# Clustered attention, mixture of experts and gated MLP in one kernel: a reordered ramp, earlier row numbers, one rounding shared by two engines

### What is the reference?

```python
# attention, 2 batches x 8 heads, 768 rows, head size 64, 16 clusters
q_assign = np.argmax(np.einsum('bhsd,hcd->bhsc', q_n, c_n), axis=-1)   # q_n, k_n, c_n are normed
k_assign = np.argmax(np.einsum('bhsd,hcd->bhsc', k_n, c_n), axis=-1)
mask = q_assign[:, :, :, None] == k_assign[:, :, None, :]
scores = np.where(mask, scale * q @ k.transpose(0, 1, 3, 2), -1e9)
x = softmax(scores) @ v                                                # rows of 8 x 64
# mixture of 8 experts, each row goes to one of them
expert_idx = np.argmax(x @ w_gate, axis=1)
out[mask] = gate_w[mask, None] * (np.maximum(x[mask] @ w1[e], 0.0) @ w2[e])   # w1 512x1024, w2 1024x512
# gated MLP, w_in 512x2048, w_out 2048x512
h = x @ w_in
g = h * np.tanh(np.log1p(np.exp(h)))
return g @ w_out
```

### What does the change do?

- Ramp, ScalarE: the table load (L710) moves from before the loop over the heads to behind the first `sim_lo` copy.
- Ramp, VectorE: the subtraction that forms `q0[0]` moves ahead of the two operations that take the turned centroids from PSUM. TensorE has 5 filling transposes there instead of 9.
- Ramp, GpSimd: for head 2, the subtraction into `q0` waits for `nat_m` 2, that is for VectorE's second `sim_hot`.
- Row numbers: VectorE computes them ahead of `split_x(1, 1)` instead of behind it. `gate_now` moves to another place in memory.
- Second MLP: VectorE rounds the middle third of the first tile of `x2_hi`, ScalarE the other two. ScalarE rounds three chunks of `w_out` instead of four ahead of that, one instead of two behind it, and one in each of the steps 0 to 3 instead of one in each of the steps 1 and 2. It waits for `xt_ready` instead of `y_saved`.

```diff
--- before.py
+++ after.py
@@ -95,6 +95,7 @@
         slot_gate = sb("slot_gate", [P, COLS])
         slot_row = sb("slot_row", [P, COLS], I32)
         early = sb("early", [P, 1], I32)
+        gate_now = sb("gate_now", [P, 1])
         NT = T // 2 * P
 
 
@@ -185,7 +186,6 @@
         ps_t = [psum(me, f"ps_t{i}", [P, 512]) for i in range(2)]
         ps_x = psum(me, "ps_x", [P, 512])
         ps_y = psum(me, "ps_y", [P, 512])
-        gate_now = mb("gate_now", [P, 1])
         xt_hi = mb("xt_hi", [P, KC, P], F32R)
         xt_lo = mb("xt_lo", [P, KC, P], F32R)
         rt = ExitStack()
@@ -350,6 +350,7 @@
         gathered = [sem(f"gathered{i}") for i in range(NTT)]
         tr_done = sem("tr_done")
         x2h_done = sem("x2h_done")
+        x2h_mine = sem("x2h_mine")
         x2_ready = sem("x2_ready")
         in_done = sem("in_done")
         u_min = sem("u_min")
@@ -540,6 +541,8 @@
                 nc.gpsimd.tensor_tensor(k1[b][:], zkq[m % 2][:], zero, ALU.add).then_inc(hi_done, 1)
                 pool.wait_ge(hi_done, m - 1)
                 nc.gpsimd.tensor_tensor(k0[b][0:D, :], zkq[m % 2][0:D, :], k1[b][0:D, :].bitcast(F32), ALU.subtract)
+                if m == 2:
+                    pool.wait_ge(nat_m, 2)
                 nc.gpsimd.tensor_tensor(q0[b][D:2 * D, :], zkq[m % 2][D:2 * D, :], k1[b][D:2 * D, :].bitcast(F32),
                                         ALU.subtract).then_inc(lo_done, 1)
                 pool.wait_ge(lo_done, m - 1)
@@ -707,7 +710,6 @@
             nc.scalar.copy(q1[0][0:D, :], stage[0:D, STAGES - 1, 0:S]).then_inc(zero_hi, 1)
             act.wait_ge(kq_loaded[1], 16)
             nc.scalar.copy(k1[1][:], zkq[1][:]).then_inc(hi_first, 1)
-            nc.scalar.preload_act_table_set("natural_log_exp_and_others")
 
             def q_mask(n):
 
@@ -784,6 +786,8 @@
                     exps(i, range(T // 2))
                 if i + 2 < NH:
                     sim_low(i + 2)
+                if i == -2:
+                    nc.scalar.preload_act_table_set("natural_log_exp_and_others")
                 if 0 <= i < NH:
                     exps(i, range(T // 2, T))
                 if i == NH - 2:
@@ -829,17 +833,17 @@
             high(E - 1, 1, expert(E - 1), lambda c: last_chunk(0, c))
             high(E, 0, lambda c: last_chunk(0, c), lambda c: last_chunk(1, c))
             w_out = lambda c: last_chunk(1, c)
-            EARLY = KC
+            EARLY = KC - 1
 
             act.wait_ge(rows_ready, 1)
             done_blocks = act.value_load(early[0:1, 0:1], min_val=E, max_val=SLOTS)
             act.wait_ge(block_stored, done_blocks + 1)
             for row in range(TT):
                 act.dma_start(x[:, row, 0:DM + 1], y_rows[row * P:(row + 1) * P, 0:DM + 1]).then_inc(gathered[row], 16)
+            total = act.value_load(table[0:1, E:E + 1], min_val=1, max_val=BLOCKS - 2)
             high(E + 1, 1, w_out, None, range(EARLY))
-            total = act.value_load(table[0:1, E:E + 1], min_val=1, max_val=BLOCKS - 2)
             act.wait_ge(x_loaded, total * 16 + 16)
-            act.wait_ge(y_saved, total)
+            act.wait_ge(xt_ready, total + 1)
 
             def x2_high(n, a):
 
@@ -859,11 +863,11 @@
                         act.wait_ge(g_used, old + 1 - old // FC2)
                 nc.scalar.copy(g_hi[s % GATES][:], t_g[:]).then_inc(gh_made, 1)
 
-            for a in range(TT):
+            for a in (0, 2):
                 x2_high(0, a)
 
             nc.scalar.preload_act_table_set("natural_log_exp_and_others")
-            high(E + 1, 1, w_out, None, range(EARLY, EARLY + 2))
+            high(E + 1, 1, w_out, None, (EARLY,))
 
             for s in range(STEPS):
                 n, f = s // FC2, s % FC2
@@ -871,8 +875,8 @@
                 nc.scalar.activation(t_u[:], t_u[:], ACT.Exp).then_inc(u_exp, 1)
                 if turned_at(n, f) is not None:
                     x2_high(n + 1, turned_at(n, f))
-                if s >= 1 and s + EARLY + 1 < CHUNKS:
-                    high(E + 1, 1, w_out, None, (s + EARLY + 1,))
+                if s + KC < CHUNKS:
+                    high(E + 1, 1, w_out, None, (s + KC,))
 
                 act.wait_ge(w_made, s + 1)
                 nc.scalar.activation(t_seed[s % 2][:], t_w[s % 2][:], ACT.Ln, bias=two[:]).then_inc(ln_made, 1)
@@ -912,14 +916,14 @@
             nc.vector.reciprocal(cst[:, 6:7], cst[:, 5:6]).then_inc(cen_chain, 1)
             dve.wait_ge(cen_chain, 6)
             nc.vector.tensor_scalar(cen_n[:], cen[:], cst[:, 6:7], None, ALU.mult).then_inc(cen_chain, 1)
+            dve.wait_ge(zero_hi, 1)
+            nc.vector.tensor_tensor(q0[0][D:2 * D, :], zkq[0][D:2 * D, :], k1[0][D:2 * D, :].bitcast(F32),
+                                    ALU.subtract).then_inc(zero_lo, 1)
             dve.wait_ge(cen_t, 1)
             nc.vector.tensor_copy(cc[:, 0, :], ps_s[:, 0, 0:P]).then_inc(cen_chain, 1)
             dve.wait_ge(cen_chain, 8)
             nc.vector.tensor_tensor(cc[:, 1, :], ps_s[:, 0, 0:P], cc[:, 0, :].bitcast(F32),
                                     ALU.subtract).then_inc(cen_ready, 1)
-            dve.wait_ge(zero_hi, 1)
-            nc.vector.tensor_tensor(q0[0][D:2 * D, :], zkq[0][D:2 * D, :], k1[0][D:2 * D, :].bitcast(F32),
-                                    ALU.subtract).then_inc(zero_lo, 1)
             nc.vector.tensor_tensor(k0[0][0:D, :], zkq[0][0:D, :], k1[0][0:D, :].bitcast(F32),
                                     ALU.subtract).then_inc(lo_first, 1)
 
@@ -1207,42 +1211,6 @@
             step(nc.vector.tensor_tensor(begun[:], last(col_no[:, 0:COLS], E), mid(table_f[:, 0:E], COLS), ALU.is_ge))
             step(nc.vector.tensor_tensor(begun[:], begun[:], mid(gap[:], COLS), ALU.mult))
 
...
-            split_x(1, 1)
             step(nc.vector.tensor_reduce(gap_min[:], begun[:], AX.X, ALU.min))
             step(nc.vector.tensor_tensor(row_f[:], gap_min[:], edges[:, 0:COLS], ALU.add))
             nc.vector.tensor_scalar_min(slot_no[:], col_no[:], float(SLOTS - 1))
@@ -1251,6 +1219,42 @@
             step(nc.vector.reduce_sum(early_f[:], is_early[:], AX.X))
             nc.vector.tensor_scalar_max(early[:], early_f[:], float(E)).then_inc(rows_ready, 1)
 
...
+            split_x(1, 1)
             dve.wait_ge(gate_full, 1)
             step(nc.vector.tensor_copy(slot_gate[:], ps_w[1][:, 1, 0:COLS]))
             step(nc.vector.tensor_tensor(slot_gate[:], ps_w[1][:, 1, COLS:2 * COLS], slot_gate[:], ALU.add))
@@ -1260,7 +1264,12 @@
 
 
             def x2_low(n, a):
-                dve.wait_ge(x2h_done, n * TT + a + 1)
+                if n > 0:
+                    dve.wait_ge(x2h_done, n * TT + a)
+                elif a == 1:
+                    dve.wait_ge(x2h_mine, 1)
+                else:
+                    dve.wait_ge(x2h_done, a // 2 + 1)
                 nc.vector.tensor_tensor(x2_lo[n % 2][:, :, a * P:(a + 1) * P],
                                         ps_turn[a if n == 0 else 0][:].rearrange("p (c n) -> p c n", c=KC),
                                         x2_hi[n % 2][:, :, a * P:(a + 1) * P].bitcast(F32),
@@ -1295,6 +1304,10 @@
                     dve.wait_ge(acc_full, n * TT + a + 1)
                     nc.vector.tensor_copy(x[:, n * TT + a, 0:DM], ps_acc[a][:]).then_inc(acc_saved, 1)
 
+            dve.wait_ge(xt_ready, total + 1)
+            dve.wait_ge(tr_done, 2)
+            nc.vector.tensor_copy(x2_hi[0][:, :, P:2 * P],
+                                  ps_turn[1][:].rearrange("p (c n) -> p c n", c=KC)).then_inc(x2h_mine, 1)
             for a in range(TT):
                 x2_low(0, a)
 
@@ -1596,7 +1609,7 @@
             keep_busy(27, ps_o[:, 0, :])
             pe.wait_ge(cen_chain, 7)
             nc.tensor.transpose(ps_s[:, 0, 0:P], cen_n[:].rearrange("p a d -> p (a d)"), ident[:]).then_inc(cen_t, 1)
-            keep_busy(9, ps_o[:, 0, :])
+            keep_busy(5, ps_o[:, 0, :])
             pe.wait_ge(cen_ready, 2)
             pe.wait_ge(consts, 1)
             for i in range(-2, NH + 1):
@@ -1712,7 +1725,9 @@
             def up2(s):
                 n, f = s // FC2, s % FC2
                 if f == 0:
-                    pe.wait_ge(x2h_done, (n + 1) * TT)
+                    pe.wait_ge(x2h_done, (n + 1) * TT - 1)
+                    if n == 0:
+                        pe.wait_ge(x2h_mine, 1)
                 if s >= 4:
 
                     pe.wait_ge(in_free, s - 3)
```

More of the change, by code:

```diff
@@ L1208, in _ @@
             step(nc.vector.tensor_tensor(begun[:], begun[:], mid(gap[:], COLS), ALU.mult))
+            step(nc.vector.tensor_reduce(gap_min[:], begun[:], AX.X, ALU.min))
+            step(nc.vector.tensor_tensor(row_f[:], gap_min[:], edges[:, 0:COLS], ALU.add))
+            nc.vector.tensor_scalar_min(slot_no[:], col_no[:], float(SLOTS - 1))
+            nc.vector.tensor_copy(slot_row[:], row_f[:])
+            step(nc.vector.tensor_scalar(is_early[:], row_f[:], float(TT * P), None, ALU.is_lt))
```

(2 more changed lines are left out.)

### What did one profiled run look like?

One profiled execution on the slowest core, in us unless ns is written; L12 is line 12 of the kernel. 1 busy time (PEld: TensorE's weight loads), 2 busy tenths in 40 slices (PEclk: granted clock), 3 DMA queues, 4 the chain that ended last, 5 costly groups with the idle time before them and its releaser, 6 DMA issues. The chain is left out here.

```text
span 812.1 us, 12021 instructions
## 1 busy us (share of the span) xinstructions
PE 792.7 (98%) x4075; PEld 644.4 (79%) x4076; DVE 569.8 (70%) x1057; ACT 340.5 (42%) x511; POOL 403.2 (50%) x299
## 2 busy tenths in 40 slices
PE   7999999999999999999999999999999999999996
PEld 7777777776777768788888888788998998998994
DVE  6676667667676677445454454489988899889884
ACT  4343434344343432234443232265654554554452
POOL 3463456556660004899998777355324223322422
PEclk9999999999999998999999999999999999999999
DMA  6433433333521023878887667360000000100101
GB/s 167 116 78 98 128 107 104 85 105 90 133 45 30 20 105 98 271 249 249 276 256 237 216 205 251 105 193 2 0 1 27 14 1 0 40 1 1 40 1 39
DMA packets 51568, 84.94 MB, mean 105 GB/s; under 512 B 17088, under 2 KB 23232, under 8 KB 51520
## 3 DMA queue, kind: packets, MB, share of 16 engines
q1 hardware_dynamic: 33184, 37.20, 15.9%
q10 hardware_dynamic: 15856, 39.00, 15.3%
q0 software_dynamic: 2480, 8.13, 2.9%
HBM read 60.51 MB, written 10.49 MB: 87 GB/s over the span
## 5 line engine op out<-in xcount | busy, mean ns | idle before, releaser
L627 POOL TENSOR_TENSOR w_lo<-stage,w_hi 128x1024 fp32r<-128x1024 f32 x71 | 169.4, 2416 | 62.1 <-ACT w_hi L821 32.4
L686 POOL TENSOR_TENSOR g_lo<-t_g,g_hi 128x384 fp32r<-128x384 f32 x64 | 69.3, 1083 | 179.5 <-ACT g_hi L860 179.5
L1365 PE MATMUL ps_o<-probs,v 128*65 128x384 f32 x384 | 139.9, 486 | 0.0
L821 ACT CAST w_hi<-stage 128x1024 fp32r<-128x1024 f32 x70 | 73.0, 1050 | 148.8 <-POOL w_lo L627 66.8
L752 ACT ACTIVATE probs<-ps_s 128x768 f32<-128x768 f32 x96 | 77.8, 810 | 121.0 <-PE ps_s L1354 121.0
L968 DVE TENSOR_REDUCE row_max<-ps_w 128x1 f32<-128x768 f32 x92 | 87.7, 955 | 42.5 <-PE ps_w L1426 42.2
L1726 PE MATMUL ps_in<-x_hi,w_hi 128*128 128x384 f32 x256 | 84.5, 338 | 1.7 <-ACT x_hi L849 1.7
L1726 PE MATMUL ps_in<-x_lo,w_hi 128*128 128x384 f32 x256 | 84.5, 338 | 0.0
L1726 PE MATMUL ps_in<-x_hi,w_lo 128*128 128x384 f32 x256 | 84.3, 337 | 0.0
L1365 PEld LDWEIGHTS ps_o<-probs,v 128*65 128x65 f32 x384 | 50.2, 137 | 38.7 <-issue 35.8
L1742 PE MATMUL ps_acc<-w_hi,g_hi 128*128 128x512 f32 x192 | 77.3, 402 | 1.2 <-ACT g_hi L860 0.7
(11 more groups left out here) (250 smaller groups left out, 1663.2 us busy)
## 6 DMA issues: line engine op xcount, KB each, us to landing
stage<-in_moe_w_dram ACTq DMA_DIRECT2D x56, 512.0 KB, 4.3
zkq<-in_kq_dram SPq DMA_DIRECT2D x16, 384.0 KB, 3.5
q<-k SPq DMA_DIRECT2D x30, 192.0 KB, 3.4
x_in<-xb SPq DMA_DIRECT2D x17, 256.0 KB, 4.0
y_rows<-y_sb SPq DMA_DIRECT2D x16, 256.5 KB, 4.5
stage<-in_moe_w_dram SPq DMA_DIRECT2D x8, 512.0 KB, 4.6
stage<-in_moe_w_in_dram ACTq DMA_DIRECT2D x8, 512.0 KB, 4.3
stage<-in_moe_w_out_dram ACTq DMA_DIRECT2D x8, 512.0 KB, 4.3
```

What stands on the lines that cost most here:

```text
L627: nc.gpsimd.tensor_tensor(w_lo[par][:, c, :], stage[:, c % STAGES, :], w_hi[par][:, c, :].bitcast(F32), ALU.subtract).then_inc(w_ready, 1)
L686: nc.gpsimd.tensor_tensor(g_lo[s % GATES][:], t_g[:], g_hi[s % GATES][:].bitcast(F32), ALU.subtract).then_inc(g_ready, 1)
L821: nc.scalar.copy(w_hi[par][:, c, :], stage[:, c % STAGES, :]).then_inc(w_hi_done, 1)
L1365: ins = nc.tensor.matmul(ps_o[0:D + 1, a, 0:HALF], v1[h % 3][:, j, 0:D + 1], probs[j % 2][:, a * HALF:(a + 1) * HALF], start=(j == 0), sto ...
```

### How fast was the old version?

| | before |
|---|---|
| median of 3 runs (lowest to highest) | 814.4 us (814.35 to 815.12) |
| profiled execution: own time, span | 813.86 us, 812.1 us |
| TensorE busy | 792.7 us (98%) |
| VectorE / ScalarE / GpSimd busy | 70% / 42% / 50% |
| granted TensorE clock, mean over the span | 0.992 |
| granted TensorE clock, 20 to 22 us and 22 to 24 us | 0.59 and 0.56 |
| first attention score (L1351) starts | 25.06 us |
| first `sim_lo` copy of ScalarE (L736) | 11.07 us, takes 0.32 us |
| VectorE's row number steps (L1246 to L1252) | 323.96 to 325.63 us |
| first block: TensorE starts (L1646), VectorE's first relu (L1230) | 323.38 us, 328.43 us after 2.50 us idle |
| second MLP: transposes (L1709) start, step 0 (L1726) starts | 525.42 us, 528.59 us |

### What did the forecast say?

TensorE, busy for 98% of the span, was taken as the bound, with time won only where it idles or burns filling transposes. Ramp 1.0, first block 1.1 and second MLP 0.4 sum to 2.5 us: 811.9 us, between 810.4 and 813.4.

### What happened to the run time?

Change in run time: -0.62%.

The changed kernel takes 809.92 us (median of 6 runs, 808.6 to 810.14), the kernel before 814.56 us beside it (6 runs, 814.31 to 815.39). The ratio is 0.9938 with a 95% interval of 0.9926 to 0.9951: faster by 4.6 us.

What follows compares the result with a forecast made beforehand.

Steps and rivals of the forecast that it cites:

- The ramp, put at 1.0 us: Ramp before the first score: VectorE's chain 1.9 us ahead, but TensorE's 14 filling transposes move only 0.7; taken as 1.0 us.
- side case, a clock that is not lowered: Ramp: if the clock is not lowered during the 14 transposes, it gives up to 1.9 us, time 811.0 us.
- The row numbers, put at 1.1 us: First expert block: 1.67 us of work fits VectorE's 2.57 us wait; TensorE's 0.99 us relu wait goes; 1.1 us.
- The second MLP, put at 0.4 us: Second MLP's start: roundings shared by two engines could end 0.8 us earlier; VectorE leaves its loop late, so 0.4 us.
- The rival, a slower kernel by two stretches of half clock on real work: Clock halves over real scores: two 3.2 us stretches cost about 3.2 us, 815.1 us; chance of slower 0.05.

### Why was the prediction wrong?

The forecast was 811.9 us in 810.4 to 813.4; measured were 809.92. The direction was right and the size was not: 4.6 us instead of 2.5. Two steps failed: a term was missing (a tile moved in memory, put at nothing), and the ramp's gain was held down by a limit that wasn't there.

**What made the kernel faster.** Two things. First the ramp before the first attention score: 2.47 us shorter in the profiled pair (25.06 to 22.59 us). With the ramp's part undone alone the ratio to the kernel before is 0.9964 instead of 0.9938, about 2.1 us of 814.6 (the intervals of the two ratios just touch). Second the move of one small tile, `gate_now`, in memory: by itself it gives a ratio of 0.9976, about 2.0 us (1.0 to 3.0), and shows as 1.4 to 1.5 us in the expert blocks. The earlier row numbers added 0.3 us in the profiled pair, the shared rounding of the second MLP nothing that could be measured.

**The placement, put at nothing.** The prediction had no term for the move of `gate_now`, one line of the diff. It shifts the weights of experts 1, 3, 5 and 7 by 32 bytes, and their blocks then take 12.29 us instead of 12.51. This appeared when the tile was moved alone, was not there when weights and activations were shifted together, and came back when the activations were shifted instead of the weights. With these 1.5 to 2.0 us in the sum the forecast would have been 809.9 to 810.4 us, so this is the largest part of the miss.

**The ramp, put at 1.0 us.** In the ramp VectorE works up to a step that caps the row maxima (`row_cap`), and TensorE then turns the result. The prediction had VectorE's chain 1.9 us ahead, but took TensorE's 14 filling transposes (3.19 us at the lowered clock) for what sets the turn, and moved them by 0.7 us only. The chain moved by 2.3 us (the capping step ended at 20.66 instead of 22.95), of which 1.1 come from the table load and the order, where 0.7 had been put. The failed step is the limit. In the changed kernel the clock was full, the 14 transposes took 1.69 us and were done at 20.99 us, and the turn began at 21.08, right behind VectorE's last step (21.03). With GpSimd's new wait taken away alone the transposes were done at 21.20 us, and the turn still waited for VectorE until 22.48. Even in the kernel before the turn waited 0.18 us for VectorE. The same ramp in an execution at full clock (the kernel before with 32 bytes put ahead of its weights) had its first score at 25.02 instead of 25.06 us, so the slow transposes had cost next to nothing. A duration that the clock had doubled was taken as a property of the work. The prediction's side case, a clock that is not lowered, named up to 1.9 us for the ramp and 811.0 us; it is what happened, and it was short too.

From 25.02 us at full clock, the first score starts at 23.98 with all of the ramp's part but GpSimd's wait, and at 22.59 with the wait: 1.0 us comes from the table load and the order together (they were not tried apart) and 1.4 us from the collision of VectorE and GpSimd. That GpSimd's subtraction stretched the capping step from 0.17 to 1.32 us was read rightly. These 1.4 us are shown for the first score only: without the wait the whole kernel took 810.33 us, 0.4 more than with it, which is within the noise.

**The old ramp was unsteady, which was not seen.** In five profiled executions with the old ramp the clock was lowered in it for 0, 3.4, 6.8, 10.2 and 10.2 us, and the first score started between 24.72 and 27.74 us. In the three with the new order of table load and low parts it was not lowered, and the score started at 22.59, 22.61 and (without GpSimd's wait) 23.98 us. So part of the gain is likely that the new ramp loses less to the clock: of 25 further runs of the kernel before, median 814.94 us, the four with the lowest mean clock (0.987) took 816.3 to 817.5 us. This may also be why the medians are 4.6 us apart and the profiled pair 3.7, but a run's mean clock doesn't say where it was lowered, and neither is shown. Eight executions don't prove that the new ramp never drops, and which of its edits keeps the clock up was not tested.

**The row numbers, put at 1.1 us.** The step read: 1.67 us of work fits into the 2.57 us in which VectorE idles ahead of the first expert block, and TensorE's wait of 0.99 us for the first relu goes. It does, and is worth 1.39 us where the clock was full in the first block: 198.90 us from the first expert matmul to the second MLP with the ramp's part undone, 200.29 us with only `gate_now` moved. In the profiled execution of the changed kernel the clock was halved for the first 3.1 us of that block instead of 0.8, and only 0.3 us was left at the second block. The mechanism was right, and the clock took most of it back in that execution.

**The second MLP, put at 0.4 us.** The step read: two engines round in less time than one, minus VectorE's late exit from its block loop. Step 0 started 0.91 us earlier relative to the transposes, and VectorE was free at 522.09 and waited for TensorE, so at step 0 this term was even too small. But the failed step is that the gain was taken as kept. With fewer chunks of `w_out` rounded ahead by ScalarE, GpSimd forms one more chunk's low part while VectorE works on the first steps. VectorE's first `t_err` took 1.80 us instead of 0.56, TensorE's longest wait for ScalarE's `g_hi` grew from 0.28 to 1.11 us, and the stage from step 0 to the last gated product `t_g` is 1.50 us longer (1.0 us in two further executions with this part). With the second MLP's part undone the ratio is 0.9942 (0.9928 to 0.9955), the same as with it within the noise. The Trainium skill, page "SBUF — State Buffer", section "Who interferes with whom", states that a VectorE instruction with two SBUF inputs contends with a GpSimd instruction that reads SBUF; `t_err` has two such inputs, and the trace agrees (1.80 us beside GpSimd's chunk, 0.56 us without it). The same overlap had been priced in the ramp and wasn't looked for here.

**The rival, a slower kernel by two stretches of half clock on real work.** It did not come: the whole is faster by 4.6 us. One stretch of half clock does lie on the first expert block, and in the profiled execution it took back about 1.1 us of what the row numbers are worth.

### What carries over to other kernels?

Before a duration goes into a sum, look at the granted clock of its window: the same 14 transposes took 3.19 and 1.69 us. Moving work on ScalarE moves what GpSimd does behind it, so ask which VectorE instruction the moved GpSimd work will meet. And a diff that moves a tile's declaration can move many other tiles: try the move alone before explaining the rest.

### What did the hardware show that was not expected?

- Matmuls of 128 by 512 on float32r data started about 0.233 us apart in blocks with one placement of their operands and about 0.228 us in blocks with another, at the same granted clock. That is 2%, and 12.51 against 12.29 us for a block. The two differ by 32 bytes in the distance between the streamed weights and the loaded activations (65,568 and 65,536 bytes between `w_hi1` and `xt_hi`). At a distance of 173,952 or 173,984 bytes (`w_hi0`) a block was never short, so the rule behind it is not known. The second MLP's matmuls of 384 columns started about 0.175 us apart before and after, although the change shifts its tiles by 32 bytes against `w_hi0`.
- The clock fell in the same ramp in some executions and not in others: 0 to 10.2 us at half clock within the old ramp. With 10.2 us of it the first score started 2.5 to 2.7 us later than at full clock (27.52 and 27.74 against 25.02 us).
